# Pooled attention with two feed-forward layers: the value product of attention by single heads, on 64-column tiles

## The chip, the cores and the metric

The kernel runs on one core of a Trainium2 chip. The metric is the device time of one execution in microseconds (us), lower is better. Times shown are the median of several executions.

## What is computed

The reference, cut to what matters here (8 batches, 8 heads, 576 positions, 64 dimensions a head):

```
k_p = k.reshape(B, H, 72, 8, D).mean(axis=3)        # 576 keys pooled by 8 to 72
v_p = v.reshape(B, H, 72, 8, D).mean(axis=3)
scores = (1 / sqrt(D)) * q @ k_p^T                  # 576 x 72 for each head
attn = exp(scores - max); attn = attn / (sum(attn) + 1e-9)
x = attn @ v_p                                      # as 4608 tokens x 512
h = x @ w_in1;  g = h - tanh(h);  y = g @ w_out1    # 512 -> 2048 -> 512
h = y @ w_in2;  g = h * cos(h);   out = g @ w_out2
```

## The kernel before

**The feed-forward layers.** The 4608 tokens make nine tiles of 512, and each layer walks over the nine. A tile takes 16 chunks of 128 hidden features: `hidden` is 12 matmuls of 512 columns into `h_ps` (line 523) and `output` is 12 into `y_ps` (line 539). Both are three products of high and low halves of the operands, so that 4-byte precision is kept with the faster matmul type. ScalarE and VectorE compute the function between the two and split its result into halves.

**The attention.** It is not a stage of its own: batch `b` is computed while tile `b - 1` of the first layer is, on the same TensorE. A batch is five units of 128 query rows (the last brings only 64 new rows). A unit is spread over three chunks: in the first `scores` (line 558, four float32 matmuls of 144 columns), in the second `turn` (line 566, transposes of the probabilities), in the third `values` (line 577). A float32 matmul shows as two weight loads and two matmuls in the profile, a transpose as one of each. The five units of batch 0 run ahead of the first tile, and batch 1 begins with the first chunk of tile 0: TensorE takes its instructions in program order, so `scores(1, 0)` stands ahead of `output(0, 0)`.

**Keys and values.** The 8 x 72 = 576 pooled keys of a batch lie one after another in `probs`. `turn` transposes them in five blocks of 128 (`VB` = 5, the last one half filled and padded with zeros). A block holds parts of two or three heads, so `vx`, the value operand, is held as eight 128x128 matrices with zeros where a key is not of the head: `values` multiplies each pair of heads by two of them, which accumulate (eight float32 matmuls).

**GpSimd (POOL in the profile)** does the pooling of the batches from 1 on: `prepare(b)` sums keys in two halves and values in blocks, each by `tree` (three additions, lines 419, 421 and 423), and then `spread_out` writes `kx` (line 446, two instructions, what `scores` waits for) and `vx` (line 460, four instructions, what `values` waits for). All the raw data go through one buffer, `kv_raw`: each part is loaded only when the tree of the part before is done. In batch 0 VectorE sums the keys and three blocks of the values (lines 905 and 910), GpSimd the other two (`tails`).

**The queues.** The sync engine (SP) issues nearly all transfers in an order written out by hand, and waits in that order: `load_kv(b, part)` for the trees, `load_q`, `store_x`, `load_w`. At the start it interleaves the first batch, the weights of the first layer and the parts of batch 1. ScalarE copies the transposed probabilities out of PSUM (`copy_turned`, line 702) and the product (`stage_x`, line 711).

Of the kernel before, what the change touches and what calls it, by code (L numbers as in the profile page):

```python
# [47 lines left out]
def pooled_attention_two_ffn_kernel(nc, q_t, k_t, v, w_in1, w_out1, w_in2, w_out2, out, x_t, y_t):  # L48
# [13 lines left out]
    VB = -(-NKEY // P)  # L62
    TAIL = NKEY - (VB - 1) * P
# [5 lines left out]
    assert TOKENS % TOK == 0 and KB == 4 and CH == 16 and PAIRS == KB and VB == PAIRS + 1  # L69
# [3 lines left out]
    with ctx:  # L73
# [8 lines left out]
        w_out_hi, w_out_lo = (sb(f"w_out_{s}", [P, CH, D], F32R) for s in ("hi", "lo"))  # L82
# [13 lines left out]
        vx = sb("vx", [P, 2 * PAIRS, P])  # L96
        ident = sb("ident", [P, P])
        in_head = sb("in_head", [P, 2, PAIRS, 2])
# [3 lines left out]
        arena = sb("arena", [P, 4960])  # L102
        kv_raw = arena[:, 0:3 * POOL * DH]
        k_sum = arena[:, 1536:1536 + PAIRS * SP].rearrange("p (j k) -> p j k", j=PAIRS)
        v_sum = arena[:, 1824:1824 + VB * DH].rearrange("p (b d) -> p b d", b=VB)
        q_raw = [arena[:, 2144 + TOK * i:2144 + TOK * (i + 1)] for i in range(2)]
# [3 lines left out]
        sets = [arena[:, 3168:4960]] + [t[:, :, :].rearrange("p a b -> p (a b)") for t in (y_stage, x_raw)]  # L110
        probs = [t[:, 0:VB * P] for t in sets]
        probs_t = [t[:, VB * P:2 * VB * P] for t in sets]
        x_stage = [t[:, 2 * VB * P:2 * VB * P + KB * P] for t in sets]
# [87 lines left out]
        def f(ap):  # L201
# [5 lines left out]
        FIRST_STEPS = 6  # L207
# [10 lines left out]
        first_kv = [kv_raw, t_words[:, 0:HALF * SEQ], t_words[:, 3 * TOK:3 * TOK + 3 * POOL * DH],  # L218
                    x_raw[:, :, :].rearrange("p a b -> p (a b)")[:, 2 * TOK:2 * TOK + 2 * POOL * DH]]

        def q_place(b, u):

            return t_words[:, 2 * TOK:3 * TOK] if isinstance(b, int) and b == 0 and u == 2 else q_raw[u % 2]
# [13 lines left out]
        def load_w(eng, layer, c):  # L237
# [20 lines left out]
        def _(sp):  # L258
# [6 lines left out]
            def load_q(b, u):  # L265
                s = u % 2
                if isinstance(b, int) and b == 0 and u == 2:
                    sp.wait_ge(first_summed, 2)
# [8 lines left out]
            def load_kv(b, part):  # L277
                if part == 0 and isinstance(b, int) and b == 1:
                    sp.wait_ge(first_summed, 1)
                elif part == 0:  # L280
                    sp.wait_ge(vx_ready, 4 * b)
# [7 lines left out]
                rows = v[b].rearrange("h (k q) d -> (h k) (q d)", q=POOL)  # L289
                w = POOL * DH  # L290
                if part == 2:
                    sp.dma_start(kv_raw.rearrange("p (b w) -> p b w", b=3),
# [677 lines left out]
```

## Time and profile before

| | |
|---|---|
| median of 3 executions | 1744.85 us (1744.52 to 1747.56) |
| span of the profiled execution, first to last instruction | 1742.5 us, mean granted TensorE clock 0.997 of full |
| time outside the span | 2.35 us, median less span; the profiled execution has no other time of its own |
| TensorE matmul busy | 1717.4 us, 99% |
| weight loads busy (beside the matmuls) | 1436.2 us, 82% |
| VectorE, ScalarE, GpSimd busy | 1159.0, 887.6, 129.7 us |
| DMA | 91.91 MB, mean 53 GB/s |

How to read it: TensorE is busy all the time, and the others are not. The matmul's busy time is modelled and overlapping, so what counts is how far the starts of successive groups lie apart. The attention lies in the first 790 us, and the first 60 us are the start-up, in which TensorE still waits.

### The profile page before, as it was taken

How to read it: one execution, taken by the hardware profiler on the slowest of the kernel's cores; microseconds unless marked ns; L12 is line 12 of the kernel's file. 1: busy time of each engine (PE TensorE's matmuls, PEld its weight loads, DVE VectorE, ACT ScalarE, POOL GpSimd, SP SyncE). 2: the span in 40 equal slices, each digit the busy share in tenths (PEclk: the TensorE clock that was granted, in tenths of full speed). 3: DMA queues.
4: the chain of work that ended last, by engine and by line, in shares of the span. 5: the costliest groups of instructions: out<-in, count | busy, mean ns of one | idle time of the engine just before them, and what ended most of it. 6: DMA issues, size and time to landing. Idle time of an engine off the chain costs nothing.

```text
span 1742.5 us, 24018 instructions
## 1 busy us (share of the span) xinstructions
PE 1717.4 (99%) x8098; PEld 1436.2 (82%) x8098; DVE 1159.0 (67%) x1941; ACT 887.6 (51%) x2080; POOL 129.7 (7%) x175
## 2 busy tenths in 40 slices
PE   6899999999999999999999999999999999999999
PEld 6788888888888888888878888888888888888887
DVE  5776666566666656665678776767676767676765
ACT  6676566665656656565566433333333333333333
POOL 4401203011020200000000000000000000000000
PEclk9999999999999999999999999999999999999999
DMA  6523113131221302011043101010101010101000
GB/s 202 158 79 101 54 46 107 32 106 35 78 75 42 105 18 76 25 40 49 1 145 97 49 0 49 1 48 0 48 0 48 0 48 0 48 0 48 0 24 25
DMA packets 91188, 91.91 MB, mean 53 GB/s; under 512 B 9216, under 2 KB 60416, under 8 KB 91136
## 3 DMA queue, kind: packets, MB, share of 16 engines
q1 hardware_dynamic: 85088, 86.53, 15.9%
q10 hardware_dynamic: 6048, 4.72, 0.9%
q8 instruction: 29, 0.48, 0.1%
q14 instruction: 23, 0.19, 0.0%
HBM read 63.96 MB, written 27.26 MB: 52 GB/s over the span
## 4 chain that ended last, share of the span: by engine, by line
PE 96%; DVE 2%; ACT 1%; DMA 0%; issue 0%; POOL 0%; SPq 0%; ACTq 0%; POOLq 0%
PE y_ps L539 45%; PE h_ps L523 44%; PE unit_ps L577 4%; PE unit_ps L558 2%; PE unit_ps L566 1%; DMA x_raw<-v 0%; ACT arena L695 0%; DVE w_out_lo L795 0%; DVE g_lo L806 0%; DVE w_in_lo L793 0%; DVE temps L819 0%; POOL vx L460 0%; DVE small L853 0%; DVE arena L870 0%; DVE temps L816 0%
## 5 line engine op out<-in xcount | busy, mean ns | idle before, releaser
L523 PE MATMUL h_ps<-x_hi,w_in_hi 128*128 128x512 f32 x1152 | 455.1, 395 | 0.0
L523 PE MATMUL h_ps<-x_hi,w_in_lo 128*128 128x512 f32 x1152 | 449.0, 390 | 0.0
L523 PE MATMUL h_ps<-x_lo,w_in_hi 128*128 128x512 f32 x1152 | 448.5, 389 | 0.0
L523 PEld LDWEIGHTS h_ps<-x_hi,w_in_lo 128*128 128x128 f32 x1152 | 216.2, 188 | 45.8
L523 PEld LDWEIGHTS h_ps<-x_lo,w_in_hi 128*128 128x128 f32 x1152 | 216.7, 188 | 42.9
L523 PEld LDWEIGHTS h_ps<-x_hi,w_in_hi 128*128 128x128 f32 x1152 | 216.3, 188 | 42.6 <-issue 0.2
L679 ACT ACTIVATE temps<-temps 128x512 f32<-128x512 f32 x144 | 91.1, 633 | 285.8 <-DVE temps L844 285.8
L816 DVE TENSOR_TENSOR temps<-temps,h_ps 128x512 f32<-128x512 f32 x144 | 98.9, 687 | 203.5 <-ACT temps L665 203.5
L539 PE MATMUL y_ps<-g_hi,w_out_hi 128*128 128x512 f32 x576 | 229.7, 399 | 2.7 <-DVE g_lo L806 2.7
L539 PE MATMUL y_ps<-g_hi,w_out_lo 128*128 128x512 f32 x576 | 225.5, 391 | 0.0
L539 PE MATMUL y_ps<-g_lo,w_out_hi 128*128 128x512 f32 x576 | 225.0, 391 | 0.0
L539 PE MATMUL y_ps<-w_out_hi,g_hi 128*128 128x512 f32 x576 | 224.3, 389 | 0.4 <-DVE g_lo L806 0.4
L539 PE MATMUL y_ps<-w_out_lo,g_hi 128*128 128x512 f32 x576 | 224.1, 389 | 0.0
L539 PE MATMUL y_ps<-w_out_hi,g_lo 128*128 128x512 f32 x576 | 224.1, 389 | 0.0
L806 DVE TENSOR_TENSOR g_lo<-temps,g_hi 128x512 fp32r<-128x512 f32 x288 | 204.7, 711 | 21.8 <-ACT g_hi L649 16.9
L657 ACT ACTIVATE temps<-h_ps 128x512 f32<-128x512 f32 x144 | 86.0, 598 | 229.7 <-PE h_ps L523 225.4
L834 DVE TENSOR_SCALAR temps<-temps 128x512 f32<-128x512 f32 x144 | 61.5, 427 | 198.4 <-ACT temps L675 198.3
L649 ACT CAST g_hi<-temps 128x512 fp32r<-128x512 f32 x288 | 177.7, 617 | 20.6 <-DVE temps L826 10.6
L675 ACT ACTIVATE temps<-h_ps 128x512 f32<-128x512 f32 x144 | 86.0, 597 | 193.2 <-PE h_ps L523 193.2
L539 PEld LDWEIGHTS y_ps<-g_hi,w_out_hi 128*128 128x128 f32 x576 | 108.6, 188 | 26.0 <-DVE g_lo L806 4.6
L539 PEld LDWEIGHTS y_ps<-g_hi,w_out_lo 128*128 128x128 f32 x576 | 108.5, 188 | 23.9
L539 PEld LDWEIGHTS y_ps<-w_out_hi,g_hi 128*128 128x128 f32 x576 | 108.2, 188 | 23.4 <-DVE g_lo L806 0.8
(101 smaller groups left out, 2228.4 us busy)
## 6 DMA issues: line engine op xcount, KB each, us to landing
arena<-q_t SPq DMA_DIRECT2D x39, 256.0 KB, 3.4
y_t<-y_stage SPq DMA_DIRECT2D x36, 256.0 KB, 2.2
x_raw<-y_t SPq DMA_DIRECT2D x36, 256.0 KB, 3.8
out<-y_stage SPq DMA_DIRECT2D x36, 256.0 KB, 2.1
arena<-k_t SPq DMA_DIRECT2D x15, 576.0 KB, 4.8
x_raw<-x_t SPq DMA_DIRECT2D x32, 256.0 KB, 4.0
x_t<-arena SPq DMA_DIRECT2D x28, 256.0 KB, 2.3
arena<-v SPq DMA_DIRECT2D x7, 768.0 KB, 5.1
```

Source lines behind the costliest of these rows:

```text
L523: last = pe.matmul(h_ps[:, c % 2, :], w[:, c, k, :], x[:, k, :], start=(k == 0 and i == 0), stop=(k == KB - 1 and i == 2))
L539: last = pe.matmul(y_ps[:, j, :], a, b, start=(c == 0 and i == 0), stop=(c == CH - 1 and i == 2), skip_group_check=True)
L558: last = pe.matmul(att_ps[s][:, at:at + 2 * SP], q_place(b, u)[:, j * P:(j + 1) * P], kx[:, j, :], start=True, stop=True)
L566: last = pe.transpose(att_ps[s][:, i * P:(i + 1) * P], probs[s][:, i * P:(i + 1) * P], ident[:, :])
L577: last = pe.matmul(att_ps[s][:, j * n:(j + 1) * n], vx[:, 2 * j + w, :], probs_t[s][:, at - n:at], start=(w == 0), stop=(w == 1))
L649: act.copy(g_hi[:, s, :], tb[:, s, :]).then_inc(g_hi_done, 1)
L657: act.activation(tb[:, s, :], h_ps[:, s, :], ACT.Square).then_inc(square_done, 1)
L675: act.activation(ta[:, s, :], h_ps[:, s, :], ACT.Identity, bias=0.25, scale=0.5 / PI).then_inc(turns_ready, 1)
L679: act.activation(td, tc, ACT.Sin, bias=PI / 2).then_inc(cos_ready, 1)
L806: dve.tensor_tensor(g_lo[:, s, :], tb[:, s, :], f(g_hi[:, s, :]), ALU.subtract).then_inc(g_split, 1)
L816: dve.tensor_tensor(tb[:, s, :], tb[:, s, :], h, ALU.mult).then_inc(cube_done, 1)
L834: dve.tensor_scalar(turns, turns, ROUND, ROUND, ALU.add, ALU.subtract).then_inc(rounded, 1)
```

## The change

Each head gets a row block of its own. The 72 keys of a head lie on partitions 0 to 71; `turn` makes eight transposes (one for each head, 72 columns of weights, 128 moving columns) rather than five; `probs_t` is 72 partitions by 8 x 128. `vx` is 72 partitions by 8 heads by 64, without zeros. `values` makes eight float32 matmuls again, one for each head, with 64 columns of weights each: even heads write partitions 0 to 63 of PSUM and odd heads 64 to 127, so that each works on half of the array's columns (a 128x64 tile). Nothing accumulates any more. `copy_turned` copies 72 x 1024 rather than 128 x 640.

The values of a batch come in three parts of 3, 3 and 2 heads on 72 partitions (`V_PARTS`), where they came in 3 blocks of 128 rows and then two (128 and 64 rows) loaded together. So `tree` runs three times over values, on 768, 768 and 512 elements, where it ran on 768, 256 and 256; the string of load and tree has one more link, and there is one more place in the queue of the sync engine (`load_kv(b, 4)`). `spread_out` writes `vx` in one instruction rather than four. In batch 0 VectorE writes its three heads directly to `vx`, and GpSimd sums the other five in one tree on 1280 elements, directly to `vx`. Their raw data lie in the memory of `w_out_lo`, so that the third load of queries and the first weights no longer wait for them. The masks `in_head` and the zero fills are gone.

The diff, cut to its core:

```diff
-        vx = sb("vx", [P, 2 * PAIRS, P])
+        vx = sb("vx", [P, HEADS, DH])
...
-        probs_t = [t[:, VB * P:2 * VB * P] for t in sets]
+        probs_t = [t[0:SP, NKEY:NKEY + HEADS * P].rearrange("p (h s) -> p h s", h=HEADS) for t in sets]
...
+        V_PARTS = [(0, 3), (3, 6), (6, 8)]
...
             elif c == 2:
                 eng.wait_ge(scores_done, 3)
-            else:
-                eng.wait_ge(first_summed, 3)
+            elif c == 0:
+                eng.wait_ge(first_summed, 2)
...
-                if part == 2:
-                    sp.dma_start(kv_raw.rearrange("p (b w) -> p b w", b=3),
-                                 rows[0:3 * P, :].rearrange("(b p) w -> p b w", p=P)).then_inc(kv_loaded, 16)
-                else:
-                    sp.dma_start(kv_raw[:, 0:w], rows[3 * P:4 * P, :]).then_inc(kv_loaded, 16)
-                    sp.dma_start(kv_raw[0:TAIL, w:2 * w], rows[4 * P:NKEY, :]).then_inc(kv_loaded, 16)
+                lo, hi = V_PARTS[part - 2]
+                sp.dma_start(kv_raw[0:SP, 0:(hi - lo) * ROW].rearrange("p (h w) -> p h w", w=ROW),
+                             v[b].rearrange("h (k q) d -> k h (q d)", q=POOL)[:, lo:hi, :]).then_inc(kv_loaded, 16)
...
                     store_x(b, 1)
+                    if prep:
+                        load_kv(b + 1, 4)
                     load_q(b, 4)
...
             load_kv(1, 3)
             load_q(1, 0)
             load_w(sp, 0, 6)
+            load_kv(1, 4)
             store_x(0, 4)
...
+                for n, (lo, hi) in enumerate(V_PARTS):
+                    pool.wait_ge(kv_loaded, 16 * (5 * (b - 1) + 3 + n))
+                    vr = kv_raw[0:SP, 0:(hi - lo) * ROW].rearrange("p (h q d) -> p h q d", q=POOL, d=DH)
+                    tree(b, 6 + 3 * n, lambda i, j: vr[:, :, i:j, :],
+                         v_sum[0:SP, lo:hi, :].rearrange("p h (o d) -> p h o d", o=1))
                 spread_out(b)
...
-                for i in range(VB):
-                    last = pe.transpose(att_ps[s][:, i * P:(i + 1) * P], probs[s][:, i * P:(i + 1) * P], ident[:, :])
+                for h in range(HEADS):
+                    last = pe.transpose(att_ps[s][0:SP, h * P:(h + 1) * P], probs[s][:, h * SP:(h + 1) * SP],
+                                        ident[:, :])
...
-                for j in range(PAIRS):
-                    for w in range(2):
-                        at = (j + w + 1) * P
-                        last = pe.matmul(att_ps[s][:, j * n:(j + 1) * n], vx[:, 2 * j + w, :],
-                                         probs_t[s][:, at - n:at], start=(w == 0), stop=(w == 1))
+                for h in range(HEADS):
+                    j, lo = h // 2, h % 2 * DH
+                    last = pe.matmul(att_ps[s][lo:lo + DH, j * n:(j + 1) * n], vx[0:SP, h, :],
+                                     probs_t[s][:, h, P - n:P], start=True, stop=True)
```

## Rows read from the trace of the kernel before

**Rows 1.** Page, part 4: the chain that ended last, by engine and line.
```profile
PE 96%; DVE 2%; ACT 1%; DMA 0%; issue 0%; POOL 0%; SPq 0%; ACTq 0%; POOLq 0%
PE y_ps L539 45%; PE h_ps L523 44%; PE unit_ps L577 4%; PE unit_ps L558 2%; PE unit_ps L566 1%; DMA x_raw<-v 0%; ACT arena L695 0%; DVE w_out_lo L795 0%; DVE g_lo L806 0%; DVE w_in_lo L793 0%; DVE temps L819 0%; POOL vx L460 0%; DVE small L853 0%; DVE arena L870 0%; DVE temps L816 0%
```

**Rows 2.** Chain in order of time, attention beside tile 0: start us, us, what.
```profile
131.65 1.78 PE unit_ps L577 x16
...
142.66 2.72 PE y_ps L539 x12
145.38 0.55 PE unit_ps L566 x5
145.93 2.76 PE h_ps L523 x12
...
151.40 1.73 PE unit_ps L577 x16
...
161.40 0.98 PE unit_ps L558 x8
```

**Rows 3.** Groups by line and shape, weight loads: busy us, mean ns | idle before.
```profile
L577 PEld LDWEIGHTS unit_ps<-arena,vx 128*128 128x128 f32 x608 | 75.1, 195 | 7.6 <-issue 2.9 <-ACT arena L702 2.0
...
L566 PEld LDWEIGHTS unit_ps<-ident,arena 128*128 128x128 f32 x190 | 22.8, 140 | 10.1 <-DVE arena L870 5.6
```

**Rows 4.** Timeline around the first scores of batch 1.
```profile
53.71 1.03 PEld L558 LDWEIGHTS unit_ps<-kx,arena 128*128 128x128 f32 x8 [3.61 <-issue]
...
53.74 1.22 PE L558 MATMUL unit_ps<-kx,arena 128*128 128x144 f32 x8 [3.21 <-issue]
...
55.00 0.76 DVE L853 TENSOR_REDUCE small<-unit_ps 128x8 f32<-128x576 f32 x1 [3.70 <-PE unit_ps L558]
```

**Rows 5.** Chain in order of time, end of the start-up.
```profile
50.53 3.21 issue
53.74 1.22 PE unit_ps L558 x8
54.96 4.34 PE y_ps L539 x12
```

**Rows 6.** Timeline of GpSimd, the sums for batch 1.
```profile
40.59 1.84 POOL L419 TENSOR_TENSOR arena<-arena 128x768 f32<-128x768 f32 x1 [6.70 <-DMA arena<-v]
...
48.10 0.74 POOL L419 TENSOR_TENSOR arena<-arena 128x256 f32<-128x256 f32 x1 [3.53 <-DMA arena<-v]
...
51.85 0.31 POOL L423 TENSOR_TENSOR arena<-arena 64x64 f32<-64x64 f32 x1
52.24 1.40 POOL L446 TENSOR_TENSOR kx<-arena,ones 64x288 f32<-64x288 f32 x2
```

**Rows 7.** Groups by line and shape, GpSimd's tree on half of the keys.
```profile
L419 POOL TENSOR_TENSOR arena<-arena 128x576 f32<-128x576 f32 x14 | 20.4, 1459 | 100.7 <-DMA arena<-k_t 100.7
...
L421 POOL TENSOR_TENSOR arena<-arena 128x288 f32<-128x288 f32 x14 | 10.0, 715 | 1.1
...
L423 POOL TENSOR_TENSOR arena<-arena 128x144 f32<-128x144 f32 x14 | 8.8, 630 | 1.1
```

**Rows 8.** Timeline of the sync engine's queue: last values of batches 1 and 3, a store.
```profile
44.60 0.34 SPq L295 DMA_DIRECT2D arena<-v  x1
...
187.96 0.34 SPq L295 DMA_DIRECT2D arena<-v  x1
...
199.11 0.41 SPq L317 DMA_DIRECT2D x_t<-arena  x1
```

**Rows 9.** Timeline of GpSimd, batch 0.
```profile
16.17 3.10 POOL L460 TENSOR_TENSOR vx<-arena,in_head 128x256 f32<-128x256 f32 x4
```

**Rows 10.** Engines in a stretch: busy us of PE, PEld, DVE, ACT, POOL, then granted clock.
```profile
55.00:58.30 3.30, 3.30 (x9) 2.52 (x8) 3.27 (x6) 2.30 (x16) 1.28 (x3) 0.50 0.55 107
```

**Rows 11.** Waits of GpSimd: us in total, times, longest us.
```profile
POOL kx L446 <- PE unit_ps L558: 277.8, 6, 46.4
```

**Rows 12.** Groups by line and shape: ScalarE's copy of the transposes.
```profile
L702 ACT COPY arena<-unit_ps 128x640 f32<-128x640 f32 x38 | 26.3, 693 | 20.3 <-PE unit_ps L566 20.2
```

More of the change, by code:

```diff
@@ L267, in load_q @@
                 if isinstance(b, int) and b == 0 and u == 2:
[L268 removed]
+                    pass
                 elif u >= 2:
@@ L448, in spread_out, with first_spread @@
                                        ).then_inc(kx_ready, 1)
[L449 to L463 removed]
+                    pool.wait_ge(kx_ready, 2 * b + 1 + n)
+                pool.wait_ge(pv_done, UNITS * b)
+                pool.tensor_tensor(vx[0:SP, :, :], v_sum[0:SP, :, :],
+                                   ones[0:SP, :, :].broadcast_to([SP, HEADS, DH]), ALU.mult).then_inc(vx_ready, 1)
+                pool.wait_ge(vx_ready, b + 1)
+            def first_spread():
+                pool.wait_ge(first_summed, 2)
+                pool.tensor_tensor(kx[0:DH, :, 0:SP], k_sum[0:DH, :, :],
+                                   ones[0:DH, :, :].broadcast_to([DH, PAIRS, SP]), ALU.mult).then_inc(kx_ready, 1)
+                pool.wait_ge(first_loaded[3], 16)
+                lo = V_PARTS[1][0]
+                vr = v_first[0:SP, lo:HEADS, :].rearrange("p h (q d) -> p h q d", q=POOL)
+                tree(0, 0, lambda i, j: vr[:, :, i:j, :],
+                     vx[0:SP, lo:HEADS, :].rearrange("p h (o d) -> p h o d", o=1))
+                pool.sem_inc(vx_ready, 1)
             def prepare(b):
@@ L488, in _ @@
             pool.affine_select(out=ident[:, :], in_=ident[:, :], compare_op=ALU.not_equal, fill=1.0,
                                base=0, pattern=[[-1, P]], channel_multiplier=1).then_inc(consts, 1)
-            for which in range(2):
-                m = in_head[:, which, :, :]
-                pool.affine_select(out=m, in_=m, compare_op=ALU.is_ge, fill=0.0, base=P * which,
-                                   pattern=[[P - 2 * SP, PAIRS], [-SP, 2]], channel_multiplier=1
-                                   ).then_inc(consts, 1)
@@ L496, in _ @@
-            pool.wait_ge(consts, 3)
-            for which in range(2):
-                m = in_head[:, which, :, :]
-                pool.affine_select(out=m, in_=m, compare_op=ALU.is_ge, fill=0.0, base=SP - 1 - P * which,
-                                   pattern=[[2 * SP - P, PAIRS], [SP, 2]], channel_multiplier=-1
-                                   ).then_inc(consts, 1)
-            pool.wait_ge(consts, 5)
-            spread_out(0)
+            first_spread()
             prepare(1)
@@ L884, in body @@
                         normalise(m)
+                    if first and c + AHEAD == CH // 2:
+                        dve.wait_ge(vx_ready, 1)
                     if first and c + AHEAD < CH:
```

116 lines of the change are left out of this document (39 added, 77 removed).

## The prediction

> **What bounds the kernel now.** I read the page's chain of waits first: 96% of the span is TensorE, and 45% and 44% are the two lines of the feed-forward layers; the three lines of attention have 4, 2 and 1% [rows 1]. So in the steady part time is what TensorE's instructions take one after another, whatever the others do, and attention costs what it inserts between the feed-forward chunks. The chain in order of time gives those insertions [rows 2]: a chunk of 12 matmuls takes 2.72 us; a `turn` 0.55 us (5 transposes, 0.110 each); `values` 1.78 us with 128 moving columns and 1.73 us with 64 (16 instructions, 0.110 each); `scores` 0.98 us (8 of 144 columns, 0.1225 each). Second I read the start-up, where TensorE does wait: it stands still for 3.21 us from 50.53 [rows 5]. The chain calls it "issue", but the next instruction, `scores` of batch 1, starts at 53.74 [rows 4], just as GpSimd ends the two `kx` instructions (52.24 + 1.40 = 53.64, [rows 6]). It is GpSimd's string of load, sum, load, sum for batch 1 that sets this moment.
>
> **Which resource paces the small matmuls.** `values` costs the same with 64 moving columns as with 128 [rows 2], so there it isn't the moving side that sets the pace but the weight load, 128 columns in both. Scores with 144 columns are slower, 0.1225 us, and 144 / 0.1225 = 1.18 columns a ns: there the moving side is the pace, which for 128 columns makes 0.109. A transpose has a shorter weight load (140 ns against 195, [rows 3]) and still comes every 0.110 us. So transposes are paced by their 128 moving columns, and narrower weights gain them nothing.
>
> **Turns.** Eight rather than five, 128 moving columns each: 3 x 0.109 = +0.33 us a unit. Could the narrower load (72 columns) help? At most if load and stream were in series, about 0.08 each, 0.67 in all, +0.12; I take +0.33, as all other rows show loads beside streams.
>
> **Values.** Again 16 weight loads and 16 matmuls, but the load has 64 columns. By the rows a load of 128 columns paces at 0.110, so one of 64 costs about 0.055 to 0.058. What is unknown is whether the two column halves work at once; no row shows a part of the array.
> - Not at once: 128 moving columns still pace at 0.109: 1.75 us for the first four units of a batch; for the last (64 moving columns) 16 x 0.058 = 0.93.
> - At once: heads alternate between halves; within a head the two passes follow one another, so 8 heads + 1 pass at 0.109: 0.97 us; the last unit stays at 0.93, by its loads.
>
> I take 1.05 us, near the lower end: adjacent heads share neither weights nor PSUM partitions, and only their order in the queue ties them.
> The Trainium skill ("TensorE: Matmul & The Clock Gate", Part 3, measured speedup) says that matmuls on different column groups run concurrently, 2.38x for three of them; no row of this trace can show it.
>
> **Entering and leaving the half-width arrangement.** `turn`, `scores` and the feed-forward matmuls use the whole array, `values` would not, so each unit goes in and out once. Before, no insertion shows a cost beyond its instructions. What could it cost? Nothing, at the lower end. At the upper, as much as emptying the array and filling it again. The row nearest to that is `scores` after the pause: from its first weight load at 53.71 to VectorE's start on the result at 55.00 is 1.29 us [rows 4], and in the steady part the same eight take 0.98 [rows 2], so fill, emptying and signal together are 0.31 us. So 0 to 0.62 us a unit for both. I take 0.45, above the middle, since the loads for the new arrangement can't be put into an array still working in the old one, and a load alone shows 195 ns [rows 3].
> The Trainium skill ("TensorEngine Tiling (Array Packing)", Key Properties) states that changing the tiling mode, not just the tile, drains the engine; it speaks against the change. With that rule twice a unit at the full 0.31 us, and `values` at 0.97, the steady sum below would be +5 us; without it, -17 us.
>
> **Steady sum.** Units 0 to 3 of a batch: 1.78 -> 1.05 + 0.45 is -0.28, turn +0.33: +0.05 us. Unit 4: 1.73 -> 0.93 + 0.45 is -0.35, +0.33: -0.02. A batch: 4 x 0.05 - 0.02 = +0.18 us; seven batches lie beside tiles of layer 1: +1.3 us. Its cover elsewhere: `copy_turned` grows from 640 to 1024 elements a partition, 693 ns x 1.6 = at most 1.11 us [rows 12], +0.4 us on ScalarE; TensorE wants it with `values`, 5.5 us after the transposes (145.93 to 151.40, [rows 2]). GpSimd has 46 us of slack before each `kx` [rows 11], so its extra link costs nothing in the steady part; in the sync engine's queue `load_q(b, 4)` and three stores stand behind the new wait, but it comes after `store_x(b, 1)`: beside tile 1 that is issued at 199.11, and the second value load of the next batch at 187.96 [rows 8], so that its tree (3.5 us of landing, 4.0 of sums) is done by about 195.5, and nobody is held.
>
> **Start-up.** Here the extra link has no cover. Before, batch 1: first values tree from 40.59, done when the next load is issued, at 44.60 [rows 8]; that load is waited for 3.53 us; two small trees from 48.10 to 51.85 + 0.31 = 52.16; `kx` to 53.64 [rows 6]. After: the tree on 768 elements is the same 4.0 us (fewer partitions don't shorten it); the second load is 432 KB rather than 384, +0.2; its tree, again 768, takes the 4.0 us which the two small ones took (4.06); then a third load, 3.5 us, and a tree on 512 elements. The key trees on 576 take 1.46 + 0.72 + 0.63 = 2.81 [rows 7], so about 2.6 for 512. Link: 3.5 + 2.6 = +6.1 us. Against this, the string begins earlier. The first value load has 432 KB rather than 768 behind the same 1 MB of weights: 6.70 us of waiting [rows 6] becomes about 5.0, -1.7. Batch 0 now ties GpSimd for one tree on 1280 elements (by 1.84 us for 768, some 3.0 + 1.6 + 0.9 = 5.5 us, to 18) rather than until 16.17 + 3.10 = 19.27 [rows 9], and the first weights and keys are issued earlier: another -1. Sum: +6.1 + 0.2 - 1.7 - 1.0 = +3.6, so `kx` at about 57.2. TensorE is ready for it no later than before (`values` of the small units is shorter, `turn` longer), so its pause grows from 3.2 to about 7 us, and all behind it moves, since VectorE's work for tile 0 also begins with these scores. Third, the clock: after the old pause it is granted at 0.50 [rows 10], and the 12 matmuls take 4.34 us rather than 2.72 [rows 5], 1.6 lost. A pause twice as long may keep it low longer: 0 to 1.6 more, I take +0.5. Start-up: +4.1 us, bounds +1 (all loads faster) to +7.
>
> **Sum.** 1742.5 + 1.3 + 4.1 = 1747.9 us of span; the median lies 2.35 above the profiled span: 1750.2, say 1750 us. 0.2% of the time (3.5 us) is about what a measurement of this kernel can tell from no change.
>
> **Rivals.**
> - *Switches nearly free, halves at once (faster).* Per batch 4 x (0.97 - 1.78 + 0.33) + (0.93 - 1.73 + 0.33) = -2.4 us, seven of them -16.7, +4.1: 1732 us. For it: before, going from one matmul type to another costs nothing that rows show. Against it: no row has a part of the array. It decides when both switches together cost less than 0.36 us (35 x 0.48 = 16.7, less 4.1, is 12.6; 12.6 / 35).
> - *Halves one after the other, switches paid.* 4 x (1.75 - 1.78 + 0.45 + 0.33) + (0.93 - 1.73 + 0.45 + 0.33) = +3.0 a batch, +21, +4.1: 1770 us. For it: the engine's queue takes instructions in order, and each head is two passes on one half. With free switches the same is +0.73 a batch: +5 + 4 = 1754 us.
> - *The start-up is hidden.* If loads for batch 1 land 3 to 4 us earlier, as three waits in the sync engine's queue go, `kx` is ready near 53.6 and only the steady sum is left: 1746 us, no change.
>
> **Chances.** Forecast 0.30 (own range 1744 to 1755), free switches 0.22, one after the other with paid switches 0.27, with free ones 0.09, hidden start-up 0.12. Slower: 0.22 of the forecast, 0.27, 0.08: 0.57. Same: 0.07 + 0.02 + 0.01 + 0.08: 0.18. Faster: 0.20 + 0.04 and the edge of the forecast: 0.25. For 8 in 10 the range must take in most of both steady rivals: 1731 to 1770 us.
>
> **What would show it in the profile after.** `turn` as 8 instructions in 0.88 us in the chain; `values` as 16 in 0.97 to 1.75, matmul starts 0.055 apart if the halves overlap and 0.109 if not; a gap before and behind `values` of 0.1 to 0.3 us each; the first `scores` of batch 1 at about 57 us, right behind `kx`. The prediction is wrong if the gaps are missing, if starts stay 0.109 apart, or if `scores` of batch 1 doesn't move. A sign that the steady part is misjudged: a batch beside a tile (32 chunks of 2.72 and five times 3.3 of attention, about 104 us a tile) changes by more than 1.5 us.

## The result and the profile after

| | before | after |
|---|---|---|
| median of the runs | 1745.11 us (1742.24 to 1747.56, 10 runs) | 1740.43 us (1738.11 to 1744.64, 10 runs) |
| profiled span | 1742.5 us | 1740.0 us |

The ratio is 0.9976, 95% interval 0.9967 to 0.9985: the changed kernel is faster by 0.24%, 4.7 us between the medians. The prediction was 1750 us and slower. The two profiled spans differ by only 2.5 us. The profiled execution of the changed kernel took 1741.86 us, 1.4 above its median. For the kernel before, an estimate from its other executions, whose times lie about 1.8 us above their spans, puts the profiled one at 1744.3, 0.8 below its median. What follows accounts for the 2.5.

I read the chain in order of time first, over attention beside tile 0, after the start-up (start us, us, what; line 529 is `turn`, 542 `values`, 521 `scores`, 486 and 502 the feed-forward chunks):

```profile
138.95 2.72 PE y_ps L502 x12
141.67 1.02 PE unit_ps L542 x16
142.70 2.95 PE h_ps L486 x12
145.65 0.98 PE unit_ps L521 x8
...
154.81 0.87 PE unit_ps L529 x8
155.69 2.75 PE h_ps L486 x12
...
161.16 0.62 PE unit_ps L542 x16
161.77 2.94 PE h_ps L486 x12
```

Against [rows 2]: `values` takes 1.02 us instead of 1.78, and 0.62 instead of 1.73 with 64 moving columns; `turn` 0.87 instead of 0.55. The tile mode (the matmuls on half of the array's columns) costs something when it is entered and left, and this cost doesn't show as a gap. It shows in the chunk behind: 2.95 and 2.94 us instead of 2.72 to 2.76. So the chain's pieces can't be compared one by one. For what one insertion costs I take the time from the start of the last feed-forward matmul before it to the start of the second one behind it, less two paces of such a matmul (0.227 us each). Medians over the occurrences after 150 us:

| insertion | before | after | difference |
|---|---|---|---|
| `values`, 128 moving columns | 1.790 | 1.225 | -0.565 |
| `values`, 64 moving columns | 1.792 | 0.815 | -0.977 |
| `turn` | 0.557 | 0.881 | +0.324 |
| `scores` | 1.000 | 0.991 | -0.009 |

A batch gains 4 x (0.565 - 0.324) + (0.977 - 0.324) = 1.62 us, seven of them 11.3. The tiles agree: from the first matmul of tile 1 to that of tile 7 took 626.2 us before and 616.6 after, 1.6 a tile.

The start-up takes it back. The end of the start-up in the same view:

```profile
52.26 3.06 PE h_ps L486 x12
55.32 8.57 issue
63.89 2.26 PE unit_ps L521 x8
66.15 2.06 PE y_ps L502 x6
```

The pause before the first scores of batch 1 is 8.57 us where it was 3.21 [rows 5], and these scores start at 63.89, 10.2 us later than in [rows 4]. GpSimd's timeline shows what they waited for (in brackets the idle time before, and who ended it; of each tree of three sums the first):

```profile
15.79 2.88 POOL L414 TENSOR_TENSOR v_first<-v_first 72x1280 f32<-72x1280 f32 x1 [6.89 <-DMA v_first<-v]
...
31.03 0.44 POOL L418 TENSOR_TENSOR arena<-arena 128x144 f32<-128x144 f32 x1
43.08 1.83 POOL L414 TENSOR_TENSOR arena<-arena 72x768 f32<-72x768 f32 x1 [11.61 <-DMA arena<-v]
...
51.96 1.85 POOL L414 TENSOR_TENSOR arena<-arena 72x768 f32<-72x768 f32 x1 [4.54 <-DMA arena<-v]
...
59.73 1.26 POOL L414 TENSOR_TENSOR arena<-arena 72x512 f32<-72x512 f32 x1 [3.83 <-DMA arena<-v]
...
62.39 1.40 POOL L425 TENSOR_TENSOR kx<-arena,ones 64x288 f32<-64x288 f32 x2
```

The step to read is 31.03 to 43.08. The keys are summed at 31.5, earlier than before (33.9), and what the first value load waits for is given. But it is issued only at 36.65, by the sync engine's queue:

```profile
34.66 0.37 SPq L253 DMA_DIRECT2D y_stage<-w_in  x1
...
36.65 0.40 SPq L291 DMA_DIRECT2D arena<-v  x1
...
47.45 0.32 SPq L291 DMA_DIRECT2D arena<-v  x1
...
55.92 0.33 SPq L291 DMA_DIRECT2D arena<-v  x1
```

Ahead of it in that queue stands `load_w(0, 3)` (34.66), which waits for the second part of VectorE's split of the first tile's tokens. In the kernel before the same two lines were:

```profile
31.31 0.37 SPq L252 DMA_DIRECT2D y_stage<-w_in  x1
...
33.91 0.37 SPq L292 DMA_DIRECT2D arena<-v  x1
```

There the weights had gone at 31.31, and the value load waited only for its own tree. Now the split is 3.35 us later, and the four weight transfers behind it take 2.0 us to issue. So the load left at 36.65 where it had been 33.91, and its tree began at 43.08 where it had been 40.59 [rows 6].

All of the 2.5 us between the two profiled spans, by the starts of the tiles (first `hidden` matmul of each, us):

| | tile 0 | tile 1 | tile 7 | tile 8 | tile 9 | last matmul |
|---|---|---|---|---|---|---|
| before | 36.8 | 145.7 | 771.9 | 860.9 | 949.5 | 1739.0 |
| after | 42.5 | 155.4 | 772.0 | 860.0 | 947.0 | 1736.5 |
| difference | +5.7 | +9.7 | +0.1 | -0.9 | -2.5 | -2.5 |

Of the +9.7, four units and a `turn` of batch 1 have already gained 0.6: the start-up costs 10.3. Units give back 11.2 up to tile 8 (10.3 + 0.9). The 10.3 us belong to this one profile: in six others that differ from it by a small edit at the start or by unused memory (all described below), tile 1 starts between 152.5 and 158.2 us. In all seven the time of the execution less that start is 1586.3 to 1588.2 us, so most of the scatter between executions is scatter of the start-up, and at its median the changed kernel pays about 8.9 us there (an estimate: 10.3 less the 1.4 by which the profiled execution was above the median).

The last 1.6 lies in tile 8, at the change to the second layer's weights, and no step of the change is near it. The kernel before has a break there in the chain:

```profile
880.16 2.73 PE y_ps L539 x12
882.89 0.02 issue
...
886.78 3.02 PE y_ps L539 x12
```

Two starts of TensorE's matmuls are 1.57 us apart there, where 0.227 is usual. After, the chain has no break:

```profile
879.16 2.72 PE y_ps L502 x12
881.88 2.72 PE h_ps L486 x12
884.60 2.72 PE y_ps L502 x12
```

### The profile page after: what moved, and what is told of

Its sections match the earlier page's. It is cut to its first block, busy times and chain, and to the rows that moved or that the text cites. A ratio compares the mean times of both kernels' runs of the same rounds, so it can differ in the third digit from the quotient of the medians.

```text
span 1740.0 us, 24211 instructions
## 1 busy us (share of the span) xinstructions
PE 1709.0 (98%) x8218; PEld 1409.8 (81%) x8218; DVE 1167.3 (67%) x1941; ACT 900.2 (52%) x2080; POOL 138.7 (8%) x138
## 4 chain that ended last, share of the span: by engine, by line
PE 95%; DVE 3%; ACT 1%; issue 1%; DMA 0%; POOL 0%; SPq 0%; ACTq 0%
PE h_ps L486 44%; PE y_ps L502 44%; PE unit_ps L521 2%; PE unit_ps L542 2%; PE unit_ps L529 2%; DVE temps L785 1%; DVE g_lo L772 0%; DMA temps<-k_t 0%; ACT arena L660 0%; DVE arena L836 0%; DVE temps L782 0%; DVE small L819 0%; PE y_ps L529 0%; DVE small L823 0%; DVE vx L879 0%
```

## Experiments: the steady part

**Halves in turn.** The changed kernel, with the even heads (lower 64 columns of the array) first and then the odd ones:

```diff
-                for h in range(HEADS):
+                for h in (0, 2, 4, 6, 1, 3, 5, 7):
```

> The eight heads of a unit in the order 0, 2, 4, 6, 1, 3, 5, 7: the four that write the lower half of the columns first, then the four of the upper; nothing else changes. If the gain of `values` comes from the two halves working at once, it goes: 16 matmuls of 128 columns at 0.109 us less one overlap, about 1.65, and 0.35 for entering and leaving, so an insertion of 2.0 us rather than 1.23 (last units 1.3 rather than 0.82); a batch +3.5 us, in all about 1765 us. Rival: the pairs that start within 6 ns in the trace are the two passes of one float32 matmul, and the order of the heads doesn't matter: insertion 1.23, 1740 us.

Measured: 1756.58 us (one execution), span 1754.8. Insertions of 1.712 us (128 columns) and 1.099 us (64), against 1.225 and 0.815. From the chain:

```profile
141.38 1.51 PE unit_ps L542 x16
142.89 2.97 PE h_ps L486 x12
...
161.37 0.90 PE unit_ps L542 x16
```

Same instructions, same data, only the order differs, and 0.49 us is gone: the halves do work at once, and that is where the gain comes from. The loss is smaller than expected, though (2.0 us an insertion and 1765 us). Strictly one after the other would be 16 x 0.109 + 0.35 = 2.09 us; measured is 1.71. The starts of the 16 matmuls form two series, each with most of its steps at 0.109 us. The trace doesn't name the half, but the second series, which begins at 141.80, can only be the upper one; three matmuls of the first are still to start then. So here the upper half ran ahead of the order written down by about three instructions.

**Products twice.** All 16 instructions of `values` a second time, to tell cost by instruction from cost by visit:

```diff
-                for h in range(HEADS):
+                for h in list(range(HEADS)) * 2:
```

> Each unit's eight products are made twice in one visit (the second set writes the same result again). It parts the insertion into a term for each matmul and one for each visit. Theory: 0.109 us for each pair of instructions and 0.35 us a visit, so 1.225 + 0.872 = 2.10 us for 128 moving columns, and for 64 columns 0.815 + 0.46 = 1.28; 7 batches x (4 x 0.87 + 0.46) = +28 us, about 1768 us. Rival: nothing is paid for the visit and the instructions cost 1.225 / 8 = 0.153 us a pair: insertion 2.45 us, about 1779 us.

```profile
147.76 1.90 PE unit_ps L542 x32
149.66 2.95 PE h_ps L486 x12
```

Measured: 1775.79 us (one execution), insertions of 2.099 and 1.282. The second set of 16 costs 2.099 - 1.225 = 0.874 us, 0.109 for two instructions side by side; with 64 columns 0.467, 0.058 for two. What is left of one visit is 1.225 - 0.874 = 0.351 and 0.815 - 0.467 = 0.348. Both widths give the same remainder, and the chunk behind is 2.95 again, not more: the remainder belongs to the visit. The time is 8 us above the expected 1768, although the insertions are as expected. They account for 28 us; the scores of batch 1 start 3.5 us later than in the changed kernel (67.4 against 63.9), and three pauses of the feed-forward matmuls between 800 and 920 us, which the changed kernel doesn't have, add about 3 us.

**Two visits.** Heads 0 to 3 one chunk earlier, heads 4 to 7 at the old place:

```diff
+                    if attend and c % 3 == 2:
+                        values(b, u, 0, range(0, HEADS // 2))
                     output(t, c, layer)
...
-                        values(b, u)
+                        values(b, u, 0, range(HEADS // 2, HEADS))
```

> Beside the tiles, heads 0 to 3 of a unit are multiplied one output chunk earlier and heads 4 to 7 where all were: one more entry and exit a unit, the same instructions. If entering and leaving the half-width arrangement costs 0.35 us, each of the two visits takes 0.44 + 0.35 = 0.79 us, together 1.58 rather than 1.23: +0.35 x 35 = +12 us, about 1752 us. Rival: the 0.35 us are the tail of a long run and not a matter of the switch: two visits of 0.61 us, 1740 us. A wait for ScalarE's copy ahead of the first visit would show as idle time and is to be taken off.

```profile
137.59 0.59 PE unit_ps L542 x8
138.18 2.98 PE y_ps L502 x12
```

Measured: 1753.02 us (one execution). Each visit of 8 instructions costs 0.793 us (0.582 with 64 columns): 4 x 0.109 + 0.35 = 0.79. Going in and out once costs 0.35 us, paid again at each visit. About 0.23 of it stands on the chunk behind. `scores` and `turn`, which are float32 matmuls on all columns, leave a remainder of 0.01 only (0.991 less 8 x 0.1225, 0.881 less 8 x 0.109), so the change of the matmul type isn't what costs. `values` now differs from them in two things, 64 columns and 72 rows of the array; no run changes one without the other.

## Experiments: the start-up

All of these are the changed kernel with one edit.

**Values before weights.** The first value load of batch 1 ahead of two weight loads in the queue:

```diff
+            load_kv(1, 2)
             load_w(sp, 0, 3)
             load_w(sp, 0, 4)
-            load_kv(1, 2)
             load_w(sp, 0, 5)
```

> Only the sync engine's order at the start: the first value load of batch 1 is issued ahead of weights 3 and 4, which wait for the second part of x. Theory: GpSimd stood idle 11.6 us because this load was held from 31.5 us (its own wait was fulfilled) to 36.65, behind a wait and four weight transfers. It is then issued at 31.5 and lands by 36, 7 us earlier; GpSimd's string and the first scores of batch 1 come 5 to 7 us earlier (57 to 59 us rather than 63.9), time 1734 to 1736 us. Rival: the string isn't what sets the start, or the weights that are now later set it: 1739 to 1742 us.

The sync engine's queue and GpSimd:

```profile
31.75 0.33 SPq L291 DMA_DIRECT2D arena<-v  x1
...
42.80 0.37 SPq L253 DMA_DIRECT2D y_stage<-w_in  x1
...
43.76 0.40 SPq L291 DMA_DIRECT2D arena<-v  x1
```

```profile
36.00 1.81 POOL L414 TENSOR_TENSOR arena<-arena 72x768 f32<-72x768 f32 x1 [4.27 <-DMA arena<-v]
...
51.03 1.84 POOL L414 TENSOR_TENSOR arena<-arena 72x768 f32<-72x768 f32 x1 [10.81 <-DMA arena<-v]
```

1739.32 us, ratio 0.9964 (0.9952 to 0.9976). The first load did leave 4.9 us earlier, so what held it was the queue. But the scores of batch 1 stood at 62.7, not at 57 to 59. That isn't even a move: with nothing changed at the start, "halves in turn" has them at 62.7 and "two visits" at 62.0. The second load now waited behind `load_w(0, 5)`, whose condition comes from VectorE too. The wait moved one place down. The theory that this one order costs the credit fell: the string now waited for VectorE's splits a second time.

**Is VectorE late because of GpSimd?** In batch 0 one `normalise` takes VectorE 3.48 us in the changed kernel:

```profile
15.81 3.48 DVE L836 TENSOR_TENSOR arena<-arena,small 128x576 f32<-128x576 f32 x1
```

It starts 0.02 us behind GpSimd's sum of 1280 elements (15.79 to 18.67, above) and ends when that one has been over for 0.6 us; undisturbed it takes 0.76. The Trainium skill ("SBUF — State Buffer", SBUF: two separate sides) says that VectorE, in an operation with two operands in SBUF, and GpSimd exclude each other for whole instructions, whichever starts first; the row agrees, 2.86 of wait and 0.6 of work. But it isn't what makes the start-up late. In "two visits" and "products twice", whose start-up is the same, the operation starts ahead of GpSimd's sum and takes 0.76 us, and the first `values` comes at 22.45 and 21.91 (22.37 in the changed kernel), the `load_w(0, 3)` split at 33.7 and 34.6 (34.6). What all three share is the late landing of GpSimd's five heads, at 15.8 to 16.9 us, where the kernel before began its sum at 12.33. Two edits were tried on this path: the sum in two parts,

```diff
-        FIRST_STEPS = 3
+        FIRST_STEPS = 6
...
-                tree(0, 0, lambda i, j: vr[:, :, i:j, :], ...)
+                for n, (lo, hi) in enumerate(V_PARTS[1:]):
+                    tree(0, 3 * n, lambda i, j: vr[:, :, i:j, :], ...)
```

> GpSimd sums the last five heads of batch 0 in a tree of three heads and one of two, rather than in one of five; six shorter instructions for three. Theory: VectorE's normalisation of the first unit took 3.48 us rather than 0.77 because it could not go on while GpSimd's instruction of 1280 elements ran (15.79 to 18.67): with 768 elements (1.85 us) it takes about 1 us less, first transposes at 18.4 rather than 19.35 us, time 0.5 to 1 us less. Rival: the long instruction isn't the cause, the normalisation takes 3.5 us again, or the time gained is lost in the string for batch 1, which starts when these trees are done: no change, 1740 us.

and the early weights one step later:

```diff
             elif c == 0:
-                eng.wait_ge(first_summed, 2)
+                eng.wait_ge(first_summed, 3)
```

> One wait back as it was: the first weights are issued only when VectorE has summed the first three heads of values (about 14 us rather than 8). Theory A: the five heads' load for GpSimd landed at 15.8 us (12.3 in the kernel before) because 1 MB of weights was on the same rings from 8.2 us on: it lands by about 13, `values` of the first unit starts up to 2 us earlier, first scores of batch 1 at 61 to 63 us, 1738 us. Rival B: the load itself is slow (72 partitions, 720 KB in one transfer) and lands at 15 to 16 us again, the weights come later, 1740 to 1743 us.

In two parts: 1742.41 us, 0.9985 (0.9976 to 0.9994), scores of batch 1 at 61.8. In that profile `normalise` took 0.76 because it started ahead of GpSimd, as in most of the other profiles; no gain against 0.9976 came with it. With later weights: 1742.51 us, 0.9981 (0.9972 to 0.999). GpSimd's five heads landed at 16.48 even so (15.79 in the changed kernel): competition with the weights isn't what makes that load slow, and nothing was gained (scores at 65.5; the interval overlaps the changed kernel's).

**Is it the form of the load?** From 6 to 15 us, with the first values under way, the DMA engines are busy but move only 245, 228 and 198 GB/s (last column; engines PE, PEld, DVE, ACT, POOL, then granted clock, DMA share):

```profile
6.00:9.00 3.00, 1.05 (x9) 0.81 (x8) 1.35 (x1) 0.43 (x1) 0.66 (x1) 1.00 1.00 245
9.00:12.00 3.00, 2.19 (x9) 1.87 (x10) 1.00 (x3) 0.04 (x1) 0.00 (x0) 0.57 1.03 228
12.00:15.00 3.00, 1.98 (x8) 1.63 (x7) 3.00 (x2) 2.50 (x16) 0.00 (x0) 0.50 0.95 198
```

Before, with rows of 128 partitions, it was 338 and 265 and then already over:

```profile
6.00:9.00 3.00, 2.26 (x15) 2.06 (x14) 1.40 (x2) 0.43 (x1) 0.66 (x1) 1.00 0.99 338
9.00:12.00 3.00, 1.62 (x14) 1.41 (x13) 2.15 (x3) 1.19 (x8) 0.00 (x0) 1.00 1.01 265
12.00:15.00 3.00, 1.64 (x12) 1.21 (x10) 2.93 (x5) 1.50 (x11) 2.36 (x5) 1.00 0.11 32
```

Two forms were tried: 64 and 8 partitions as separate loads (`first_values_64_and_8`), and one load for each head, so that each reads one piece of memory (`first_values_by_head`).

> The changed kernel, only that each of the two value loads of batch 0 is issued as two transfers, partitions 0 to 63 and 64 to 71. In the changed kernel these loads run at 200 to 250 GB/s where the others of the start run at 330, and the five heads land at 15 to 16.5 us rather than 12.3. Theory A: a transfer over 72 partitions is spread unevenly over the DMA engines; 64 partitions are spread evenly, so the rate stays above 280 GB/s and the five heads land at 13 to 14 us, first scores of batch 1 1 to 2 us earlier. Rival B: the rate is low for another reason (the order of 2 KB rows in memory, the query loads with 512-byte packets beside it): it lands at 15 to 17 us again, time 1740 us.

> The changed kernel, with the values of batch 0 loaded by one transfer for each head (72 rows of 2 KB that lie one after another in memory), eight in all, rather than by two that step over the heads. Theory: the rate fell from 330 to 200 to 250 GB/s because neighbouring packets of these transfers lie 147 KB apart in memory; in order they run at 300 and more, and the five heads land at 13 to 14.5 us, although three more issues (0.5 us each) stand ahead of them; time 1739 us. Rival: the rate stays at 200 to 250 GB/s at 6 to 15 us and the landing at 15 to 17 us, as with 64 and 8 partitions: then it's neither, and the query transfers of 512-byte packets, of which the changed kernel has a third in that stretch, are what is left.

64 and 8: 234, 204 and 214 GB/s, the values landed at 14.76, 1740.99 us, 0.998 (0.9971 to 0.9989). The rate is no higher, so the uneven 72 partitions are not the cause. By head: 246, 254 and 276 GB/s, the values landed at 14.75, 1741.06 us, 0.9977 (0.9967 to 0.9987). The rate rose, the time didn't, and landings in nine profiles with the same first loads scatter from 14.9 to 16.9. That the order in memory slows the load is possible, and not shown; the third load of queries, which now runs beside these loads (issued at 4.03 us, where it was 7.62), remains as another cause.

**All values of batch 1 ahead.** One load brings all eight heads of batch 1 to `v_first`, as soon as batch 0's are summed there. The string has one link instead of three. (`v_first` lies in the memory of `w_out_lo`, so VectorE's first write to that half now waits for these sums.)

```diff
+                if isinstance(b, int) and b == 1:
+                    sp.wait_ge(vx_ready, 1)
+                    sp.wait_ge(first_summed, 3)
+                    sp.dma_start(v_first[0:SP, :, :],
+                                 v[1].rearrange("h (k q) d -> k h (q d)", q=POOL)).then_inc(v1_loaded, 16)
+                    return
...
             load_kv(1, 1)
+            load_kv(1, 2)
             load_w(sp, 0, 3)
             load_w(sp, 0, 4)
-            load_kv(1, 2)
             load_w(sp, 0, 5)
-            load_kv(1, 3)
             load_q(1, 0)
             load_w(sp, 0, 6)
-            load_kv(1, 4)
```

> Batch 1's values don't go through the one buffer: all eight heads are loaded at once to the place where those of batch 0 lay, as soon as those are summed; the three trees then follow one another without a load between. Theory: the string of load and tree is what holds the first scores of batch 1 (63.9 us, TensorE ready at 55.3). The second key tree ends at about 32, three value trees take 4 + 4 + 2.6 us, so `kx` is ready by 45 and TensorE doesn't wait: first scores at 54 to 56 us, no low clock behind them, 8 to 10 us less: 1731 us. Rival: TensorE then waits for something else at that place (weights on the same rings, VectorE's halves of them), and only 2 to 4 us come back: 1737 us.

```profile
36.84 2.21 POOL L421 TENSOR_TENSOR v_first<-v_first 72x768 f32<-72x768 f32 x1 [4.42 <-DMA v_first<-v]
...
50.29 1.40 POOL L432 TENSOR_TENSOR kx<-arena,ones 64x288 f32<-64x288 f32 x2
```

```profile
54.53 1.12 PE unit_ps L553 x16
55.65 4.05 PE h_ps L497 x12
59.70 0.98 PE unit_ps L532 x8
60.68 2.74 PE y_ps L513 x12
```

1735.43 us, ratio 0.994 (0.9926 to 0.9953): 5.0 us below the changed kernel's median, faster than both kernels, and between the theory (1731) and its rival (1737). `kx` is ready at 51.7 instead of 63.8, the "issue" piece of 8.57 us is gone, and the scores start at 59.7, when TensorE gets to them. TensorE itself gets there 9 us later than the 50.5 of [rows 5]. Part of this is batch 0: the first `hidden` starts at 43.8 (42.5 in the changed kernel, 36.8 before). Another part is new. GpSimd's sums of values now run beside VectorE's splits of the first weights, and both get longer (first two lines of the chain, then GpSimd's timeline):

```profile
39.76 1.40 DVE w_out_lo L772
...
42.36 2.22 DVE w_out_lo L772
```

```profile
41.69 2.34 POOL L421 TENSOR_TENSOR v_first<-v_first 72x768 f32<-72x768 f32 x1
```

Such a split takes 0.60 us of the chain in the kernel before, and such a sum 1.83 in the changed kernel. So the 5.0 us are what is left after a new cost of some 3.6 us (by the timeline, four splits between 39.7 and 47.0 take 6.3 us, where four of 0.68 would be 2.7). Three kernels that add something against that to this one: the sum in two parts as above (`ahead_and_split`), the third queries loaded ahead of GpSimd's values (`third_q_first`),

```diff
+            load_q(0, 2)
             first_part(3)
-            load_q(0, 2)
```

and that with the load in 64 and 8 partitions (`ahead_q_64_8`).

> The two together: values of batch 1 ahead and GpSimd's first tree in two. If both theories hold, about 1730 us, 0.5 to 1 us under the kernel with the values ahead alone; if GpSimd's long instruction doesn't matter, the same as that.

> The kernel with batch 1's values ahead, and the third load of queries issued before the five heads of values instead of behind them. There TensorE waited 3.8 us for these queries, with the first transposes queued behind the third scores. Theory: the queries land at about 12 us rather than 17, the first transposes start at about 16 rather than 19.6 us; but `values` of the first unit then waits for GpSimd's sums (22 us), so 1 to 2 us are gained: 1734 us. Rival: the sums of the first values are the longer chain anyhow and come later by what the queries take, no gain: 1735 to 1737 us.

> All three: batch 1's values ahead, third queries first, the first value loads as 64 and 8 partitions. If theory A of the transfers holds, first values at about 14 us and the whole start 2 to 3 us earlier than with the values ahead alone: 1732 to 1733 us; if it doesn't, as the kernel with the third queries first.

Nothing more was gained: 1737.42 us, 0.9956 (0.9943 to 0.997); 1737.01, 0.9954 (0.9941 to 0.9968), where the first `turn` started at 15.4, but the first `values` at 21.8, since the values landed later; and 1737.68, 0.9953 (0.994 to 0.9967). Batch 0 needs both loads, and to change their order only changes which of them is late.

**The link alone, in the kernel before.** The two last value blocks, which were loaded together, get a wait and a place in the queue each:

```diff
+                elif part == 3:
+                    sp.dma_start(kv_raw[:, 0:w], rows[3 * P:4 * P, :]).then_inc(kv_loaded, 16)
                 else:
-                    sp.dma_start(kv_raw[:, 0:w], rows[3 * P:4 * P, :]).then_inc(kv_loaded, 16)
                     sp.dma_start(kv_raw[0:TAIL, w:2 * w], rows[4 * P:NKEY, :]).then_inc(kv_loaded, 16)
...
                     store_x(b, 1)
+                    if prep:
+                        load_kv(b + 1, 4)
```

> The kernel before, with nothing of the change but one more link in GpSimd's string: the last 64 rows of a batch's values are loaded only when the tree of the 128 rows ahead of them is done (they were loaded together), and the sync engine has the new wait at the two places that the change gives it. Same bytes, same sums. Theory: the string sets the first scores of batch 1; one landing, about 3 us, is added: `kx` ready at 56 to 57 us rather than 53.6, TensorE's pause 6 us rather than 3.2, and 0 to 1.6 us for the lower clock behind it: 1748 to 1749.5 us. In the steady part nothing. Rival: the order of the string isn't what counts, but the slower batch 0 and the value loads of the changed kernel: no change, 1745 us.

```profile
48.16 0.99 POOL L423 TENSOR_TENSOR arena<-arena 128x256 f32<-128x256 f32 x1 [2.97 <-DMA arena<-v]
...
52.67 1.14 POOL L423 TENSOR_TENSOR arena<-arena 64x256 f32<-64x256 f32 x1 [2.59 <-DMA arena<-v]
```

1746.67 us against 1745.0, ratio 1.001 (1.0001 to 1.0019). The link costs one landing, 2.59 us, and moved the scores from 53.7 to 56.3. The tiles were as long as before (104.4 us between starts): in the steady part the extra wait is free, as predicted. (With unused memory alone added, the scores of the kernel before start at 54.4, so 2.6 us is well above that scatter of 0.7.) Of the 2.6 us the median shows 1.7, below the +3 expected.

## Experiments: the pause at the second layer's weights

The first two profiles of the old arrangement, the kernel before and the one with one more link, have the pause at 885 and 887, and the arena starts at another place in memory in the new one, since the tensors ahead of it shrank. Unused bytes put it at the other kernel's place modulo 512:

```diff
+        apart = sb("apart", [P, 112])    # in the kernel before
+        apart = sb("apart", [P, 16])     # in the changed kernel
         ones = sb("ones", [P, 1, 1])
```

> This is the kernel before with 448 bytes a partition of unused memory ahead of the small tensors and the arena, so that the arena starts at the same place modulo 512 bytes as in the changed kernel. Nothing else differs. Background: in both profiles of the old arrangement the first pair of weights of the second layer (loads to the arena) takes 5.6 to 5.8 us from issue to landing and TensorE stands still for 1.13 to 1.34 us at about 885; in every profile of the new arrangement it takes 3.9 us and TensorE doesn't stop. Theory (place in memory): the load is slower because of where the arena starts; then this kernel shows 3.9 us and no pause, and is 1.2 to 1.6 us faster than before: ratio 0.9992. Rival (the values' arrangement or the order of transfers does it): pause of 1.1 to 1.6 us stays, ratio 1.0000. Start-up and insertions stay as before in both.

> This is the changed kernel with 64 unused bytes a partition (as much as the removed mask took) ahead of the arena, so that the arena starts at the same place modulo 512 bytes as in the kernel before. Theory (place in memory): the first weights of the second layer take 5.6 us to land, TensorE stops for 1.1 to 1.6 us at about 885, about 1742 us. Rival (not the place): 3.9 us, no pause, 1740.4 as the changed kernel, ratio to the kernel before 0.997 to 0.998.

The kernel before, moved: 1744.33 us, 0.9996 (0.9987 to 1.0005); the pause is still there, with starts 0.95 us apart and a landing of 5.2 us (5.8 before). The changed kernel, moved: 1743.27 us, 0.9987 (0.9978 to 0.9996); no pause, landing 3.6. Place in memory isn't what makes it. Nor does it need the old `values`: of 14 profiles of the new arrangement one has it, "products twice", 1.42 us at 916.8, and that is the one whose tiles were longest. All three of the old arrangement have it. So 16 of 17 profiles fall as the arrangement says, and by what way is open. For the result it means that 1.6 of the 2.5 us of span goes with the change but isn't explained by the cheaper units. The moved kernel also shows the scatter of the start-up: its tile 1 starts 10.8 us behind the kernel before, the changed one's 9.7.

## Why the prediction was wrong

Two terms failed, in opposite directions. The steady sum had each visit of `values` too dear, most of all with 64 moving columns, where it let the weight loads of the two halves follow one another (+1.3 us for all units, measured -11.3). The credit in the start-up, "the string begins earlier" (-2.7), came out as +2.5. Step by step:

- **Turns.** +0.33 predicted, +0.324 measured; narrower weights (118 ns against 140 in [rows 3]) gain nothing. Right.
- **Values, at once or not.** At once, as taken, with 16 instructions in 8 steps of 0.109 (the two halves start 6 ns apart, not the 0.055 us of the prediction's sign). But the step "8 heads + 1 pass at 0.109", raised to 1.05 us, was mis-sized: 0.874.
- **Values with 64 moving columns.** Here the step failed in its mechanism. I let the narrow weight loads pace at 0.058 each, one after another, 0.93 us. Measured 0.467 for 16: the loads of the two halves overlap as well. That is 0.46 us too much in one unit of five.
- **In and out.** 0.45 taken out of 0 to 0.62, 0.351 measured. The Trainium skill ("TensorEngine Tiling (Array Packing)", Key Properties) says that a change of the tiling mode drains the engine. That there is such a cost at each visit, "two visits" shows; the sum of +5 us that I worked out from the rule had it at 0.62. Its place was wrong: I looked for gaps on both sides, there are none, and it lies mostly in the chunk behind.
- **Steady sum.** For the first four units 1.05 + 0.45 = 1.50 stood for 1.225, for the last 1.38 for 0.815. Three errors in the same direction, none large, but they multiply by 35: +1.3 us predicted, -11.3 measured, 1.6 us a tile, which is past the 1.5 that the prediction itself named as the sign of a misjudged steady part. My own rival with halves at once decided at 0.36 us for both switches, and the measured value is 0.35: that bound was sound, but it used 0.97 and 0.93 for the values. With 0.874 and 0.467 and the predicted start-up of 4.1 us the change pays as long as the switches cost less than 0.53; with the measured start-up of 10.3, less than 0.35 (by the prediction's figures for the rest) or 0.38 (by the measured ones), so the kernel lies right at the edge. I put 0.22 on it.
- **Start-up, the link.** +6.1 predicted; from 55.92, when the third load is issued, to 62.3 is 6.4. Right. Second load and its issue: +0.2 predicted, +1.4 measured (4.37 from the start of the first tree to the issue of the second load instead of 4.01, and 4.51 from issue to tree instead of 3.50).
- **Start-up, the credit.** Here the step failed that says "the string begins earlier", -2.7. It began 2.5 us later (43.08 against 40.59). Two assumptions fell. The first value load was to land faster for having 432 KB instead of 768, 5.0 us instead of 6.7; behind the weights it took 6.4 (only in "values before weights", ahead of them, 4.2). And it was to be issued earlier, since GpSimd would be done with batch 0 at 18. GpSimd was done at 21.6 (19.3 before), because its five heads landed at 15.8; its sums of keys still ended 2.4 us earlier than before, at 31.5, but the load was issued 2.7 us later. I hadn't asked what stands ahead of it in the sync engine's queue: a weight load that waits for VectorE's split, which came 3.35 us later, behind batch 0's later values. The prediction's sum looked at that queue for the steady part and not for the start-up.
- **Clock.** Behind the pause the granted clock is 0.50 until 67.4 (windows: 0.50 from 63.90 to 67.40), as long as before (54.9 to 58.4). So the +0.5 taken for this is not seen. But in batch 0 it was at half from 9.4 to 26.5, before only from 17.4 to 24.2, and once more from 33.3 to 43.5, where the kernel before had full clock; the prediction didn't have this, and no run parts its cost from that of the late loads.
- **Start-up sum.** 2.5 + 1.4 - 0.1 + 6.4 = 10.2 by `kx`, 10.3 by the tiles; +4.1 predicted, outside its bounds of +1 to +7.
- **Slack.** GpSimd still waits up to 35.1 us before each `kx` (206.7 in total; [rows 11] had 277.8), and the extra place in the queue costs nothing beside tiles. Right.

The two errors, 12.6 us too high in the steady part and 6.2 too low in the start-up, partly cancel, which is why 1740 lies inside the range: that is luck. The pause at the second layer's weights, 1.6 us, had no term. Together they make, within 0.1, the 7.9 us between the predicted span, 1747.9, and 1740.0; the rest up to 9.8 is the profiled execution's 1.4 above its median and the time outside the span, taken as 2.35 where the executions with both numbers show 1.7 to 1.9. The direction turned on the steady sum, and by little: -11.3 and +10.3 leave -1.0 in the profiled pair.

## What to carry to other kernels

Price a narrower array tile by two numbers that were steady here: instructions side by side at the pace of their moving columns (0.109 us for two with 128, 0.058 with 64), and 0.35 us for each visit to the tile mode (72 rows, 64 columns, float32). So alternate the halves and keep the visits few. A saving that is small for each unit needs its terms to 0.05 us before the sign of the sum can be told; when a term is only bounded, try the sum at both bounds for each kind of unit. And where a change adds a link to a serial string at the start, follow the in-order queue that issues its loads and not only the engine that sums; taking the loads out of the shared buffer (one load ahead, 5.0 us) was worth as much as the whole change (4.7 us), even though the sums that it moved then slowed VectorE.

## What the runs showed of the hardware

- Going in and out of the half-column matmuls cost 0.35 us a visit, at both widths, with 8 instructions or 32.
- Two column halves of the array overlap both matmuls and weight loads, and one started about three instructions ahead of the order written (1.71 us with the halves in turn, where strict order would give 2.09 and full overlap 1.23). The Trainium skill ("TensorE: Matmul & The Clock Gate", Part 3) says that matmuls of different tiles run at once, which the 0.109 us for two show. It also says that matmuls keep their written order in start and end; across the two halves the starts of "halves in turn" show otherwise, by the reading of its two series above.
- A VectorE operation on two SBUF operands took 3.48 us instead of 0.76 because GpSimd's instruction had begun 0.02 us earlier; started first, the same operation took 0.76.
- While the first values were loaded on 72 partitions, with 2 KB pieces that step over the heads, all queues together moved 198 to 245 GB/s; with the loads on 128 partitions it was 265 to 338. The cause is open.
